# An attention and two-layer feed-forward kernel: turned copies, weight splits and block order rearranged

### What does this kernel compute?

```python
# 1. attention, 8 heads of 64, a causal window of 128 keys and 4 sink keys
scores = scale * np.matmul(q, k.transpose(0, 1, 3, 2))
keep = (pos[None, :] < n_sink) | ((rel >= 0) & (rel < window))
a = softmax(np.where(keep, scores, -1e9));  x = np.matmul(a, v)
# 2. eight experts (512 -> 1024 -> 512), weighted by a gate balanced in 8 rounds
P = balance(np.exp(x @ w_gate))
for e in range(8): out += P[:, e:e + 1] * (np.maximum(x @ w1[e], 0) @ w2[e])
# 3. a gated product (512 -> 1536 -> 512)
return ((x @ w_a) * (x @ w_b)) @ w_out
```

### What was edited?

ScalarE's `pair(p)` now copies turned group 0 ahead of `outputs_hi`, and group 3 ahead of the last two exponentials, which stand behind the split of pair p + 3. VectorE's sums and reciprocals for pair p + 1 move from the end of `pair(p - 1)` into `pair(p)`, and the copy to `wide` moves from the head of `scale_outputs` to the end of the pair before. All three pieces of sub 0 are split in pair 5 and all three of sub 1 in pair 6, on both engines, with the sums on GpSimd ahead of them; before, sub 1 came behind the attention. The last pair's turned groups alternate between two sets of PSUM banks. SyncE, ScalarE and VectorE have the `fits == 1` block first and the general one as its Else; GpSimd and TensorE keep their order. In layer 2 the turned groups stand earlier among the products, and from then on VectorE does both second additions ahead of the two products. ScalarE's program has the same order (not shown), and SyncE's, GpSimd's and ScalarE's edits of the general case are left out too.

```diff
@@ -191,6 +191,10 @@
         TURN_ORDER = (0, 1, 3, 2)
+        def turned_bank(p, q, a):
+
+            return (S_BANK if p == PAIRS - 1 and q % 2 else T_BANK) + a
+
         def t_sums_before(p):
             return min(p, 2 * B) + 3 * max(p - 2 * B, 0)
...
@@ -513,13 +517,14 @@
                         sink_columns(p + 3)
                     output_sums(p)
                     outputs_lo(p)
+                    if p == PAIRS - 4:
+                        pool.wait_ge(s["qk_lo"], 2 * PAIRS)
+                        weight_sums(0, 0)
                     token_parts_lo(p)
-                pool.wait_ge(s["qk_lo"], 2 * PAIRS)
-                weight_sums(0, 0)
+                weight_sums(0, 1)
                 outputs_lo(PAIRS - 2)
                 outputs_lo(PAIRS - 1)
-            weight_sums(0, 1)
             token_parts_lo(PAIRS - 1)
             weight_sums(1, 0)
             pool.wait_ge(s["lmax_part"], 1)
...
@@ -569,9 +574,12 @@
                 i = TURN_ORDER[q]
                 for a in range(2):
                     r = 2 * (p % B) + a
-                    bank = T_BANK + a
-
-                    pe.wait_ge(s["turn_act"] if a == 0 else s["turn_dve"], 4 * p + q + 1)
+                    bank = turned_bank(p, q, a)
+
+                    ahead = 4 * p + q + (1 if p < PAIRS - 1 or q == 0 else 0)
+                    pe.wait_ge(s["turn_act"] if a == 0 else s["turn_dve"], ahead)
+                    if p == PAIRS - 1 and q == 1:
+                        pe.wait_ge(s["masked"], 4 + 2 * QT * PAIRS)
                     if i < 3:
                         parts = []
                         for kb in (2 * i, 2 * i + 1):
...
@@ -754,10 +762,9 @@
                 scores(0, range(QT))
                 for p in range(-1, PAIRS - 1):
                     if p >= 0:
-                        widen(p)
                         weigh(p)
                     pair(p)
-                widen(PAIRS - 1)
+                    widen(p + 1)
                 weigh(PAIRS - 1)
                 pe.wait_ge(s["wide_in"], PAIRS)
...
@@ -930,15 +937,19 @@
                         mm.then_inc(s["z_ps"], 1)
             FULL = ("P1", "P5", "P2", "P6", "P3", "P7")
-            for x, name in enumerate(FULL):
+            LEAD_TURNS = {"P1": (12,), "P5": (13,), "P2": (14,), "P6": (15, 16), "P3": (17,), "P7": (18,)}
+            FIRST_TURNS = {"P1": (19,), "P5": (20,), "P2": (21,), "P6": (22, 23)}
+            for name in FULL:
                 gated_product(name, 0, 0)
-                turn_sums(12 + x)
+                for v in LEAD_TURNS[name]:
+                    turn_sums(v)
             for k in range(KT):
-                for x, name in enumerate(FULL):
+                for name in FULL:
                     gated_product(name, 1, k)
                     if k == 0:
-                        turn_sums(18 + x)
-                    if k == 0 and x == 0:
+                        for v in FIRST_TURNS.get(name, ()):
+                            turn_sums(v)
+                    if k == 0 and name == "P1":
                         gated_product("P4", 0, 0)
                 if k + 1 < KT:
                     gated_product("P1", 0, k + 1)
...
@@ -1046,26 +1057,28 @@
                     nc.scalar.copy(xoh[:, 2, k, b, :], x32[:, 2, k, b, :]).then_inc(s["t_hi"], 1)
             def pair(p):
-                if p >= 0:
-                    outputs_hi(p, False)
                 for q in range(4):
                     if p >= 0 and p + 1 < PAIRS:
                         copy_turned(p + 1, q)
+                    if p >= 0 and q < 2:
+                        outputs_hi(p, q == 1)
                     if p >= 0 and q == 0:
-                        outputs_hi(p, True)
                         next_values(p)
                     if p + 2 < PAIRS and q < 3:
-                        exps(p + 2, (2 * q, 2 * q + 1))
+                        exps(p + 2, (2 * q, 2 * q + 1) if q < 2 or p < 0 else (2 * q,))
                     if p == -1:
                         copy_turned(p + 1, q)
                 if 2 <= p + 3 < PAIRS:
                     split_pair_hi(p + 3)
+                if 0 <= p and p + 2 < PAIRS:
+                    exps(p + 2, (QT - 1,))
                 if 0 <= p < PAIRS - 1:
                     token_parts_hi(p)
                 if p == PAIRS - 3:
-                    ws_hi(0, 0, (0,))
+                    ws_hi(0, 0, (0, 1, 2))
                 if p == PAIRS - 2:
-                    ws_hi(0, 0, (1, 2))
+                    act.wait_ge(s["scores"], 2 * QT * PAIRS)
+                    ws_hi(0, 1, (0, 1, 2))
             def general_head(j, c, b, a):
                 head = 2 * ((j * KC + c) * B + b) + a
...
@@ -1163,7 +1176,6 @@
                             ws_hi(n + 1, sub, (j,))
             token_parts_hi(PAIRS - 1)
-            ws_hi(0, 1, (0, 1, 2))
             group(0, 0, opening=True)
             group(0, 1)
             for pi in range(B):
...
@@ -1339,14 +1349,16 @@
                 if p >= 1:
                     dve.wait_ge(s["pv_done"], 2 * p)
                 w = 3 * P if i == 2 else 512
-                nc.vector.tensor_copy(pt[:, 1, i, 0:w], ps[:, T_BANK + 1, 0:w]).then_inc(s["turn_dve"], 1)
+                nc.vector.tensor_copy(pt[:, 1, i, 0:w], ps[:, turned_bank(p, q, 1), 0:w]).then_inc(s["turn_dve"], 1)
+
+            def take_wide(p):
+                dve.wait_ge(s["recip_wide"], p + 1)
+                nc.vector.tensor_copy(wide[:], ps[:, WIDE_BANK:WIDE_BANK + 2, 0:HT]).then_inc(s["wide_in"], 1)
             def scale_outputs(p):
                 i, b = divmod(p, B)
                 k = i % 2
-                dve.wait_ge(s["recip_wide"], p + 1)
-                nc.vector.tensor_copy(wide[:], ps[:, WIDE_BANK:WIDE_BANK + 2, 0:HT]).then_inc(s["wide_in"], 1)
                 dve.wait_ge(s["wide_in"], p + 1)
                 for half, place in enumerate((i // 2, 2 + i // 2)):
                     dve.wait_ge(s["pv_done"], 2 * p + half + 1)
...
@@ -1399,18 +1411,20 @@
                             mask_scores(p + 2, (2 * q, 2 * q + 1))
                     if p == -1:
                         copy_turned(p + 1, q)
-                if p + 2 < PAIRS:
-                    row_sums(p + 2)
+                    if -1 <= p < PAIRS - 1:
+                        if q == 1:
+                            row_sums(p + 1)
+                        elif q == 2:
+                            reciprocals(p + 1)
                 if 2 <= p + 3 < PAIRS:
                     split_pair_lo(p + 3)
-                if p + 2 < PAIRS:
-                    reciprocals(p + 2)
+                if -1 <= p < PAIRS - 1:
+                    take_wide(p + 1)
+                if p == PAIRS - 3:
+                    ws_lo(0, 0, (0, 1, 2))
                 if p == PAIRS - 2:
                     token_parts_lo(p)
-                if p == PAIRS - 3:
-                    ws_lo(0, 0, (0,))
-                if p == PAIRS - 2:
-                    ws_lo(0, 0, (1, 2))
+                    ws_lo(0, 1, (0, 1, 2))
             def logits_out(pi):
                 for half in range(2):
...
@@ -1469,7 +1483,17 @@
                 nc.vector.tensor_copy(x32_flat[rows, bass.ds(at, P)], ps[rows, O_BANK, 0:P]).then_inc(s["d_lo"], 1)
             fits = chosen(dve)
-            with dve.If(fits == 0):
+            with dve.If(fits == 1):
+                in_window()
+                split_pair_lo(0)
+                make_mask()
+                mask_scores(0, (0, 1))
+                split_pair_lo(1)
+                for p in range(-LEAD, PAIRS):
+                    if p == -1:
+                        gate_parts_lo()
+                    pair(p)
+            with dve.Else():
                 dve.wait_ge(s["d_pos"], 2)
                 for jh in range(2):
                     with dve.Fori(0, QT // 2) as j3:
...
@@ -1507,17 +1531,7 @@
                 dve.sem_inc(s["x_ready"], 1)
                 gate_parts_lo()
                 ws_lo(0, 0, (0, 1, 2))
-
-            with dve.If(fits == 1):
-                in_window()
-                split_pair_lo(0)
-                make_mask()
-                mask_scores(0, (0, 1))
-                split_pair_lo(1)
-                for p in range(-LEAD, PAIRS):
-                    if p == -1:
-                        gate_parts_lo()
-                    pair(p)
+                ws_lo(0, 1, (0, 1, 2))
             links = 0
...
@@ -1764,27 +1777,27 @@
             x2_lo(12)
             x2_lo(13)
             add_a(0, 0)
-            x2_lo(14)
-            x2_lo(15)
+            for v in (14, 15, 16):
+                x2_lo(v)
             add_a(0, 1)
-            x2_lo(16)
+            x2_lo(17)
             add_a(0, 2)
-            for v in (17, 18, 19, 20):
+            for v in (18, 19, 20):
                 x2_lo(v)
             for k in range(KT):
                 t = k // B
                 add_b(k, 0)
+                if k == 0:
+                    x2_lo(21)
                 gated(k, 0)
                 if k > 0:
```

(6 more changed lines are left out.)

53 lines of the change are left out of this document (26 added, 27 removed).

### What did one profiled run look like?

One profiled execution on the slowest core, in us unless ns is written; L12 is line 12 of the kernel. 1 busy time (PEld: TensorE's weight loads), 2 busy tenths in 40 slices (PEclk: granted clock), 3 DMA queues, 4 the chain that ended last, 5 costly groups with the idle time before them and its releaser, 6 DMA issues.

```text
span 1444.1 us, 21020 instructions
## 1 busy us (share of the span) xinstructions
PE 1404.1 (97%) x7592; PEld 1258.3 (87%) x7592; DVE 789.1 (55%) x1507; ACT 499.1 (35%) x1081; POOL 206.0 (14%) x263
## 2 busy tenths in 40 slices
PE   4998999999999999999999999999999999999999
PEld 3777889888899988889988889998888989999998
DVE  5887665545445454444545444454544666656665
ACT  5785232322223232232423223242322443332331
POOL 1246010101101010110101101010112311101100
PEclk9999999999999999999999999999999999999999
DMA  4320100001100010100001010000101011101002
GB/s 141 101 86 30 30 30 30 30 30 59 30 29 29 29 42 21 53 29 29 29 29 58 15 44 29 29 29 29 59 15 30 15 33 42 32 28 45 30 1 88
DMA packets 49725, 56.48 MB, mean 39 GB/s; under 512 B 2432, under 2 KB 37376, under 8 KB 49664
## 3 DMA queue, kind: packets, MB, share of 16 engines
q1 hardware_dynamic: 44768, 53.26, 11.4%
q10 hardware_dynamic: 4896, 2.41, 0.6%
HBM read 52.51 MB, written 3.15 MB: 39 GB/s over the span
## 4 chain that ended last, share of the span: by engine, by line
PE 88%; DVE 5%; ACT 5%; issue 2%; POOL 0%; DMA 0%; DVEq 0%; POOLq 0%
PE ps L656 29%; PE ps L658 28%; PE ps L657 28%; ACT pr L1004 2%; DVE st L1722 1%; ACT pt L1013 1%; PE ps L727 1%; DVE wide L1349 0%; PE ps L586 0%; ACT st L1188 0%; DVE pr L1321 0%; ACT hh L1195 0%; DVE wsl L1385 0%; DVE acc L1761 0%; DVE x L1353 0%
## 5 line engine op out<-in xcount | busy, mean ns | idle before, releaser
L656 PE MATMUL ps<-xoh,wsh 128*128 128x384 f32 x1232 | 417.6, 339 | 5.4 <-ACT st L1120 2.8
L658 PE MATMUL ps<-xol,wsh 128*128 128x384 f32 x1232 | 415.0, 337 | 0.0
L657 PE MATMUL ps<-xoh,wsl 128*128 128x384 f32 x1232 | 414.6, 337 | 0.0
L656 PE MATMUL ps<-w2h,hh 128*128 128x512 f32 x912 | 361.1, 396 | 0.8 <-DVE acc L1604 0.8
L658 PE MATMUL ps<-w2l,hh 128*128 128x512 f32 x912 | 360.2, 395 | 0.0
L657 PE MATMUL ps<-w2h,hl 128*128 128x512 f32 x912 | 360.0, 395 | 0.0
L1609 DVE SCALAR_TENSOR_TENSOR acc<-ps,g_now,acc 128x512 f32<-128x512 f32 x180 | 135.2, 751 | 201.6 <-PE ps L658 201.6
L656 PEld LDWEIGHTS ps<-xoh,wsh 128*128 128x128 f32 x1232 | 233.0, 189 | 12.9 <-DVE st L1722 3.7
L657 PEld LDWEIGHTS ps<-xoh,wsl 128*128 128x128 f32 x1232 | 233.0, 189 | 3.7
L658 PEld LDWEIGHTS ps<-xol,wsh 128*128 128x128 f32 x1232 | 232.7, 189 | 0.0
L658 PEld LDWEIGHTS ps<-w2l,hh 128*128 128x128 f32 x912 | 171.9, 188 | 39.5
(11 more groups left out here) (148 smaller groups left out, 1306.9 us busy)
## 6 DMA issues: line engine op xcount, KB each, us to landing
raw<-in_w_dram SPq DMA_DIRECT2D x32, 512.0 KB, 3.5
raw<-in_w_dram SPq DMA_DIRECT2D x16, 1024.0 KB, 5.2
rk<-in_k_dram SPq DMA_DIRECT2D x8, 384.0 KB, 3.5
rq<-in_q_dram SPq DMA_DIRECT2D x8, 384.0 KB, 4.1
raw<-in_w_a_dram SPq DMA_DIRECT2D x6, 512.0 KB, 3.4
raw<-in_w_b_dram SPq DMA_DIRECT2D x6, 512.0 KB, 3.5
raw<-in_w_out_dram SPq DMA_DIRECT2D x6, 512.0 KB, 3.6
out_dram<-acc SPq DMA_DIRECT2D x12, 256.0 KB, 2.0
```

The source lines that it names most:

```text
L656: nc.tensor.matmul(o, ah, bh, start=first, stop=False, skip_group_check=True)
L657: nc.tensor.matmul(o, al, bh, start=False, stop=False, skip_group_check=True)
L658: return nc.tensor.matmul(o, ah, bl, start=False, stop=last, skip_group_check=True)
```

### How long did it take before?

| | before |
|---|---|
| median of 3 runs | 1442.23 us (1441.18 to 1443.77) |
| the profiled execution | 1445.95 us, of it the span 1444.1 us |
| TensorE busy, matmuls | 1404.1 us (97%) |
| VectorE busy | 789.1 us (55%) |
| ScalarE busy | 499.1 us (35%) |
| GpSimd busy | 206.0 us (14%) |
| DMA | 56.48 MB, mean 39 GB/s |

### What was expected?

TensorE, busy 1404.1 of 1444.1 us, was taken as the bound, leaving only idle time and clock to win. Five terms sum to 15.5 us, less 0.2 for the moved jump: 15.3, median 1426.9 us, range 1424 to 1432.5.

### Faster or slower?

The edit saved 0.81% of the run time.

| | before | after |
|---|---|---|
| median, on the same chip | 1442.35 us (1441.18 to 1443.77, 4 runs) | 1431.17 us (1428.94 to 1432.20, 4 runs) |
| profiled execution, of it the span | 1445.95 us, 1444.1 us | 1432.20 us, 1430.4 us |
| mean granted clock, profiled execution | 0.996 | 0.998 |

The ratio is 0.9919 (95% interval 0.9907 to 0.9930): 11.2 us less, against a forecast of 15.3. The profiled execution lost 13.75 us.

A forecast was written before the change was run, and what follows sets the result against it.

The forecast's parts named there:

- Start: Kernel start: attention directly follows the flag on VectorE, so TensorE's first matmul comes sooner; 5.2 us won, bounds 0 and 5.7.
- the first rival: Start gives nothing, as TensorE's own fetch or another load holds it to 15 us; 1432.1 us, chance 0.10.
- Periods: Attention's pairs: early `wide` starts masks and exponentials sooner; 0.1 us a period, 0.4 in all, bounds -0.7 and 1.4.
- Last pair: First turn to logits: two waits removed, 2.5 won, less about 1.9 for VectorE's queueing; 0.6 us won, bounds -1.5 and 2.5.
- the third rival: Last pair: VectorE's late copies leave TensorE idle and the clock may fall; 3 us lost, 1430, chance 0.07.
- P6: First P6, behind the logits: earlier splits remove the stall of 2.95 and slow clock of 2.90; 5.8 us won.
- Layer 2, opening: Layer 2's start: earlier turned groups remove the idle 2.12 and slow stretch of 1.58; 3.5 us won, bounds 1.5 and 3.7.
- Layer 2, the rest: Layer 2 behind its opening: the later order of additions and products costs nothing; forecast 0.
- The jump at its new place: VectorE's jump at the attention's end, about 130 us: 0.2 us lost; a rival had it cost 5, 1432, chance 0.13.
- From the profile to the median: Whole kernel: the profiled execution lies 3.7 us above the runs' median, so 1430.7 profiled becomes 1426.9 us.

The follow-up runs named there:

- Experiment 2: Changed kernel with TensorE's block of the attention also ahead of its general block; median 1430.19 us, ratio 0.9919 against the kernel before.
- experiment 11: Changed kernel with VectorE's copy of `wide` back at the head of `scale_outputs` for pairs 0 to 6; median 1431.02 us, ratio 0.9921 against the kernel before.
- experiment 12: Changed kernel with ScalarE's old order inside a pair, VectorE's early copy of `wide` kept; median 1429.46 us, ratio 0.9905 against the kernel before.
- Experiment 4: Changed kernel with VectorE's third addition in layer 2 back behind the second product; median 1435.78 us, ratio 0.9958 against the kernel before.
- experiment 5: Changed kernel with layer 2's turned groups back at their old places on all three engines, additions kept; median 1433.60 us, ratio 0.9937 against the kernel before.
- Experiment 3: Changed kernel with the first expert's weight splits and GpSimd's sums back at their old places; median 1434.40 us, ratio 0.9951 against the kernel before.
- 6: Changed kernel with the last pair's row sums and reciprocals at the start of pair 6 on VectorE; median 1429.18 us, ratio 0.9908 against the kernel before.
- experiment 1: Kernel before with only the block order changed on SyncE, ScalarE and VectorE, attention ahead of the general block; median 1441.56 us, ratio 0.9992.
- 8: 7 plus TensorE's block of the attention ahead of its general one; median 1431.11 us, ratio 0.9920 against the kernel before.
- 10: 9 plus TensorE's attention block first and its wait for the last `wide` behind the jump; median 1426.63 us, ratio 0.9889 against the kernel before.
- 9: 7 with VectorE's two weight pieces behind the last `wide` copy and pair 6's low parts; median 1428.87 us, ratio 0.9904 against the kernel before.
- 7: Changed kernel, last pair freed: its reciprocals in pair 5, weight pieces and second half's split later, GpSimd's output split earlier; median 1430.20 us, ratio 0.9916.

### Why was the prediction right, and where it was not?

**The direction and the range** (1424 to 1432.5) were right, the size was 4 us too large in the median. Two steps failed, one wait was missed, and one correction was of the wrong kind. That the total still lay inside the range is partly luck: the start and the last pair gave 5.7 us less than forecast, and layer 2 gave 3.43 that I had put at nothing. Without that 3.43 the median would have been about 1434.6.

**Start: mis-sized, 2.7 instead of 5.2.** "TensorE waits for exactly this instruction, so its first matmul moves" held only until TensorE's own jump became the last to end. The text named that jump and bounded it from below by 0, and then took the upper end by analogy with ScalarE, whose start says nothing of TensorE's program: ScalarE's general block is one operation in a loop and a few copies, TensorE's has sixteen heads written out. Experiment 2 shows the price, 2.6 us: the first rival, TensorE's own jump, came true for nearly half of the gain (whether it is a fetch, no run shows). 0.46 of the 3.15 at the first matmul was lost again on the way to the first `widen`, where the wait ahead of the fourth turn was 1.87 instead of 1.41 and matmuls were slow until 14 us behind the first instead of 12; how much each cost stays open.

**Periods: right in size, half right in cause.** I gave the 0.1 per period to the early `wide`, and ScalarE's order nothing. With ScalarE's order and without the early copy all of the 0.14 is there (experiment 11), with the early copy and the old order 0.08 (experiment 12). Either removes most of the same delay.

**Last pair: 2.57 lost instead of 0.6 won, the third rival.** The logits came 0.69 us sooner, not 6. The queueing on VectorE was worked out nearly right: without a clock fall it is 0.3 won (experiment 12) against 0.6. What failed is the chance of the third rival: "the pause of 1.35 did not bring that" is one execution. The granted clock of the last pair with its pauses in nine kernels:

| kernel | pauses, us | clock in the pair |
|---|---|---|
| before | 1.35, 0.24, then 1.15 | 1.00 |
| after; 4; 5; 2 | 1.48, 0.18, 1.73 | 0.77; 0.77; 0.88; 0.89 |
| 11 | 2.47, 0.41 | 0.76 |
| 3; 6; 12 | 0.29, 1.72; 1.76, 0.57; 1.74, 1.69 | 1.00 |

Pauses of nearly the same sum ended with and without a fall. It does not come in every execution of one program either: the four of the changed kernel had mean clocks of 0.998, 0.998, 0.999 and 1.00 over the span and took 1432.20, 1431.96, 1430.38 and 1428.94 us. Why one execution has it and another doesn't stays open; no run tried it.

**P6: right,** 5.87 against 5.8. Experiment 3 brings the stall back with the splits alone.

**Layer 2, opening: right in this execution,** 3.78 against 3.5; experiment 5 gives it to the turned groups, and shows that the wait is the lasting part and the slow stretch behind it an accident.

**Layer 2, the rest: missed, 3.43.** "The later order of additions and products costs nothing, as VectorE is busy 55% and TensorE waits for it nowhere there" was wrong in its ground. TensorE did wait, ten times 0.3 us, in a gap that no list shows. Experiment 4 shows cause and size: one addition put back costs 0.34 us a half, as before.

**The jump at its new place: right for this kernel,** hidden, 2.21 us on VectorE (128.80 to 131.01). In experiment 1, where it took 1.95, P6 lost 0.88 by it, because GpSimd's sums lay beside what came late. The Trainium skill, "Runtime: NRT & Kernel Launch", section "Instruction fetch mechanics", gives the branch a fetch but no price; here it was 5.69 us on VectorE with the loads running, and about 2 where the DMA share was 0.16 and 0.02. The traces show these times, not a fetch.

**From the profile to the median.** I took the 3.7 us between the profiled execution and the median as a constant. It goes with the clock: of the 15 executions of the kernel before that ran beside experiments 1 to 4, three with a mean granted clock of 1.00 took 1440.48, 1441.03 and 1441.11 us; the profiled one, with 0.996, took 1445.95. The sum took back 2.90 and 1.58 us of stretches at 1.2 GHz, together 4.48, close to the 4.9 between 1445.95 and these three, so the median execution can have them only in part. With a mean clock of 1.00 on both sides the change is worth about 1441.03 - 1428.94 = 12.1 us (they are from two rounds; in the round of the 1428.94 the fastest run of before took 1441.18), in the two profiled executions 13.75.

### What carries over to other kernels?

Read the distance from start to start of the bound engine's operations, not only its waits: a gap that the modelled end of a matmul covers is in no list, and ten of them cost 3.4 us, more than the 2.78 of the longest listed wait behind the start. Before a wait is priced, ask what is next on the waiting engine itself, its own program's jumps first; a jump is cheap where the last semaphore ahead of it comes early and nothing behind it is urgent. And sum the clock's share apart from the stalls', since one execution's slow stretch may be missing in the next.

### What did the runs show of the hardware?

- A jump over a block: 5.69 us on VectorE and 2.6 of delay on TensorE at the start, 1.95 to 2.21 on VectorE at the end of the attention; on TensorE at the end of the attention 4.82, 4.89 and 4.84 from the last semaphore ahead of it to the first matmul behind it (experiments 2, 8 and 10), of which 1.71, 5.35 and 1.54 showed as a gap of the matmuls. The 5.35 is longer than its jump because the matmuls had ended at 117.61, ahead of the semaphore at 118.08.
- A VectorE weight piece of 128x512 took 0.68 us alone (before, at 124.27) and 1.30 to 1.48 beside GpSimd; GpSimd's sum of 128x256 took 0.73 alone and 2.07 beside VectorE (experiment 1), ending at 130.10, 0.60 behind VectorE's split. The Trainium skill, "SBUF — State Buffer", section "Who interferes with whom", says that a VectorE instruction with two SBUF inputs contends with a GpSimd one that reads SBUF, and calls the port pair that they share an exclusive lock. The rows agree so far as the sum ended 0.60 behind the split, which is most of its 0.73. They leave something open: the sum had started 0.80 us ahead of the split (128.03 and 128.83), beside copies whose input is in PSUM, and was not done when the split began.
- The granted clock of experiments 9 and 10 stayed at 1.00 (up to 140 us) through single waits of 1.2 to 1.5 us; the waits of 2.39 (7) and 5.35 (8) were followed by 0.61 and 0.51. The wait of 2.12 in layer 2 was followed by a fall in the profiled execution of before and by none in experiment 1.
